# Combined-weight sums moved ahead and their DMAs to SyncE, and subtractions of the second layer moved from GpSimd to VectorE

**Trace summary.** The page is one execution under the profiler, slowest core; times in us unless marked ns, Lnnn a source line. Parts: engine busy times, 40 slices in busy tenths (PEclk is TensorE's granted clock), DMA queues, the critical chain, the costliest instruction groups (busy, mean ns, idle before and its releaser), DMA issues.

```text
span 1238.1 us, 15417 instructions
## 1 busy us (share of the span) xinstructions
PE 1142.4 (92%) x5018; PEld 917.5 (74%) x5018; DVE 929.4 (75%) x1280; ACT 637.0 (51%) x1081; POOL 653.7 (53%) x544
## 2 busy tenths in 40 slices
PE   9998828979899999998999998999999999899999
PEld 8877616757676877676877676787777688677898
DVE  6888925857878777887777787877688777777766
ACT  8855603435665445664444666444565544565322
POOL 4637765862566454466455357545357545356410
PEclk9999968989999999999999999999999999999999
DMA  9677556652223654223653322654222453332462
GB/s 375 211 242 262 183 162 193 187 201 102 103 102 92 164 153 137 73 98 102 154 153 136 103 73 98 151 152 140 102 102 69 132 153 136 104 124 89 125 170 84
DMA packets 135360, 176.12 MB, mean 142 GB/s; under 512 B 92400, under 2 KB 106864, under 8 KB 122480
## 3 DMA queue, kind: packets, MB, share of 16 engines
q0 software_dynamic: 20160, 124.79, 30.4%
q1 hardware_dynamic: 114688, 49.83, 14.6%
q10 hardware_dynamic: 432, 0.52, 0.1%
HBM read 147.98 MB, written 27.13 MB: 141 GB/s over the span
## 4 chain that ended last, share of the span: by engine, by line
PE 57%; DVE 19%; issue 8%; POOL 8%; ACT 6%; DMA 2%; SPq 0%; ACTq 0%; DVEq 0%; POOLq 0%
PE ring L2027 23%; PE out_acc L2009 9%; PE y_acc L2009 9%; PE ring L2112 6%; DVE h_lo L1717 3%; POOL w_in L899 2%; DVE act L1883 2%; PE y_acc L1940 2%; PE y_acc L2146 2%; DVE w_in L1733 2%; DVE x_ops L1634 2%; PE ring L2043 1%; POOL h_lo L884 1%; DVE w_in L1743 1%; DVE w_in L1728 1%
## 5 line engine op out<-in xcount | busy, mean ns | idle before, releaser
L2027 PE MATMUL ring<-x_ops,stream 128*128 128x512 f32 x1260 | 311.0, 393 | 26.6 <-issue 22.8
L2027 PEld LDWEIGHTS ring<-x_ops,stream 128*128 128x128 f32 x1260 | 238.3, 190 | 81.1 <-issue 23.5
L899 POOL TENSOR_TENSOR w_in<-w_in 128x512 f32<-128x512 f32 x100 | 155.1, 1551 | 243.0 <-DVE w_in L1728 242.6
L1717 DVE TENSOR_TENSOR h_lo<-act,h_hi 128x512 fp32r<-128x512 f32 x240 | 207.2, 863 | 67.9 <-ACT h_hi L1170 67.1
L2027 PE MATMUL ring<-y_ops,stream 128*128 128x512 f32 x840 | 216.3, 398 | 15.7 <-DVE y_ops L1768 11.6
L1156 ACT ACTIVATE act<-w_in 128x512 f32<-128x512 f32 x180 | 112.5, 633 | 220.7 <-POOL h_lo L884 119.3
L2009 PE MATMUL y_acc<-h_hi,wd 128*128 128x512 f32 x560 | 197.7, 400 | 18.3 <-DVE h_lo L1717 18.3
L1170 ACT CAST h_hi<-act 128x512 fp32r<-128x512 f32 x280 | 170.1, 622 | 82.2 <-DVE act L1872 41.9
L2009 PE MATMUL out_acc<-h_hi,wd 128*128 128x512 f32 x560 | 192.8, 394 | 16.7 <-POOL h_lo L884 10.3
L2027 PEld LDWEIGHTS ring<-y_ops,stream 128*128 128x128 f32 x840 | 154.9, 189 | 65.9 <-issue 21.2
L2009 PEld LDWEIGHTS y_acc<-h_hi,wd 128*128 128x128 f32 x560 | 105.2, 188 | 56.5 <-DVE h_lo L1717 33.8
(11 more groups left out here) (289 smaller groups left out, 1871.1 us busy)
## 6 DMA issues: line engine op xcount, KB each, us to landing
stream<-combined POOLq DMA_DIRECT2D x100, 1024.0 KB, 5.1
stream<-combined POOLq DMA_DIRECT2D x20, 512.0 KB, 4.4
combined<-wg SPq DMA_DIRECT2D x12, 512.0 KB, 8.1
combined<-wg POOLq DMA_DIRECT2D x12, 512.0 KB, 4.3
qk_in<-in_k_dram SPq DMA_DIRECT2D x9, 512.0 KB, 8.6
qk_in<-in_q_dram SPq DMA_DIRECT2D x9, 512.0 KB, 9.8
v_in<-in_v_dram SPq DMA_DIRECT2D x72, 64.0 KB, 2.4
combined<-wu SPq DMA_DIRECT2D x8, 512.0 KB, 5.6
```

Of the source, the lines that this page charges most:

```text
L899: nc.gpsimd.tensor_tensor(c22, u_sum[i % 2], t_sum, ALU.add).then_inc(c22_ready, 1)
L1717: nc.vector.tensor_tensor(h_lo[:, slot, :], act[:, curve_slot(i, k), :], f32(h_hi[:, slot, :]), ALU.subtract).then_inc(unit_lo[k], 1)
L2027: ins = nc.tensor.matmul(part_bank(i, part), streamed(group_base(p) + i, s, w_part, at), made[:, 0 if x_part else 1, OPERAND[part], :], st ...
```

**Starting point.**

| | us |
|---|---|
| median of 3 runs (lowest, highest) | 1240.96 (1239.03, 1242.14) |
| the profiled execution, its span | 1239.94, 1238.1 |
| busy: PE | 1142.4 (92%) |
| busy: DVE | 929.4 (75%) |
| busy: POOL | 653.7 (53%) |
| busy: ACT | 637.0 (51%) |
| chain that ended last, shares | PE 57%, DVE 19%, issue 8%, POOL 8%, ACT 6%, DMA 2% |
| one set of weight sums on POOL, 121.57 to 138.30 | 16.7, of which 8.3 arithmetic |
| gated groups, POOL's sum L899 from 408.06 to 445.46 | 7.5 each |

**Computes.**

```python
# N = 6016 tokens, C = 256, first layer 1536 wide, second layer 2048 wide, all float32
qn = q / (norm(q, axis=1) + 1e-06);  kn = k / (norm(k, axis=1) + 1e-06)
a = softmax(kn.T @ qn / tau)                      # 256 x 256
x = v @ a
xn = x / sqrt(mean(x * x, -1) + 1e-06) * rms_g
g = xn @ w_gate
y = (g * sigmoid(g) * (xn @ w_val)) @ w_out       # first layer, gated
h = y @ w_in2
out = (h - tanh(h)) @ w_out2                      # second layer
```

**Change tried.** It has four parts. The raw weight loads and the stores of the weight sums go from POOL's DMA queue to SP's, and eight sets (before: six) are summed before pair 1, two (before: four) in it. In the wide groups the subtraction of the tangent of block 1, the x differences of the next pair, and the low part of v go from POOL to DVE. The values of blocks 0 and 2 are made in the PSUM bank of P2 and P4 (`block_at`) and stay there until `low_block` has read them, so that P6 and P7 of the next group wait for `unit_lo[0]` and `unit_lo[2]`, in gated groups for `curve_ready[0]` and `unit_made[0]`. The cast and the low part of block 2 are made in the group itself, behind `next_x` on DVE.

```diff
+    EARLY_SETS = 8
+        def block_at(i, k):
+            if i >= G and k in (0, 2):
+                return part_bank(i, P2 if k == 0 else P4)
+            return act[:, curve_slot(i, k), :]
...
         def load_raw(eng, c):
+            if c < 2:
+                eng.wait_ge(bank_full, before(0, ("value", 2 * c + 1)) + 1)
+                eng.wait_ge(plain_stored[c], SET_DMAS)
+            elif c < EARLY_SETS:
+                eng.wait_ge(sums_stored[c - 2], SET_DMAS)
...
             store_plain(0)
+            load_raw(sp, 0)
             sp.wait_ge(unit_ready, RAW_UNITS)
             load_v(2, TILE)
+            store_plain(1)
+            load_raw(sp, 1)
             load_block(7)
-            store_plain(1)
...
             store_plain(4)
+            store_sums(0)
             load_block(10)
+            load_raw(sp, 2)
             store_plain(5)
+            store_sums(1)
             load_block(11)
+            load_raw(sp, 3)
...
-            for c in range(GV):
-                if c == 0:
-                    free_raw(1)
-                    load_raw(pool, 1)
+            for c in range(EARLY_SETS):
                 add_sums(c)
-                if 0 < c < GV - 1:
-                    free_raw(c + 1)
-                    load_raw(pool, c + 1)
                 split_sums(c)
-                pool.wait_ge(combined_ready, c + 1)
-                store_set(pool, c, 0, [sums_part(c, h) for h in range(2)], sums_stored[c])
             load_group(1, 0)
...
 # POOL, pair(p)
-                    if i == V_LOW_AT[0]:
-                        split_v(2 * p + 1, TILE if p < PAIRS else SHORT)
-                    if i == V_LOW_AT[1] and p < PAIRS:
-                        split_v(2 * p + 2, TILE)
...
                         nc.gpsimd.tensor_tensor(act[:, 3, :], c22, act[:, 3, :], ALU.subtract).then_inc(unit_made[3], 1)
-                        pool.wait_ge(curve_ready[1], unit_count(p, i, 1))
-                        nc.gpsimd.tensor_tensor(act[:, 1, :], c12, act[:, 1, :], ALU.subtract).then_inc(unit_made[1], 1)
-                        if g == 4 and p < PAIRS:
...
-                        if g == 5 and p < PAIRS:
...
...
# ACT, pair(p), wide groups
                         copy_p1(p, i)
-                        cast_block(p, i - 1, 2)
                         copy_p5(p, i)
...
-                        curve(p, i, 2, ACT.Tanh, c21)
+                        curve(p, i, 2, ACT.Tanh, part_bank(i, P4))
                         act_e.wait_ge(c12_ready, n)
                         curve(p, i, 1, ACT.Tanh, c12)
+                        cast_block(p, i, 2)
                         if p < PAIRS:
                             next_x(p, i - G)
...
# DVE, pair(p), wide groups
                         add_u(p, i)
-                        low_block(p, i - 1, 2)
                         add_t(p, i)
                         low_block(p, i - 1, 1)
-                        if p < PAIRS:
-                            next_x(p, i - G)
-                        else:
-                            last_x(i - G)
...
-                        nc.vector.tensor_tensor(slot, part_bank(i, P2), slot, ALU.subtract).then_inc(first_read, 1)
+                        nc.vector.tensor_tensor(part_bank(i, P2), part_bank(i, P2), slot,
+                                                ALU.subtract).then_inc(first_read, 1)
                     make_c21(p, i)
...
                         low_block(p, i, 0)
...
-                        nc.vector.tensor_tensor(act[:, 2, :], c21, act[:, 2, :], ALU.subtract).then_inc(unit_made[2], 1)
+                        nc.vector.tensor_tensor(part_bank(i, P4), part_bank(i, P4), act[:, 2, :],
+                                                ALU.subtract).then_inc(unit_made[2], 1)
+                        dve.wait_ge(curve_ready[1], unit_count(p, i, 1))
+                        dve.wait_ge(c12_ready, group_base(p) + i + 1)
+                        nc.vector.tensor_tensor(act[:, 1, :], c12, act[:, 1, :], ALU.subtract).then_inc(unit_made[1], 1)
+                        if p < PAIRS:
+                            next_x(p, i - G)
+                        else:
+                            last_x(i - G)
+                        low_block(p, i, 2)
...
# PE, pair(p)
-                        second = (curve_ready[0], n) if 0 < i < G else (first_read, wide_base(p) + max(i - G, 0))
-                        freed = {P1: (sum_u, n), P6: second, P5: (c12_ready, n), P7: (c21_ready, n)}
+                        if 0 < i < G:
+                            second, fourth = (curve_ready[0], n), (unit_made[0], gated_count(p, i - 1))
+                        else:
+                            second, fourth = (unit_lo[0], n), (unit_lo[2], wide_base(p) + max(i - G, 0))
+                        freed = {P1: (sum_u, n), P6: second, P5: (c12_ready, n), P7: fourth}
```

More of the change, by code:

```diff
@@ L134, in build @@
     SET_DMAS, RAW_DMAS = 32, 64
-    WIDE_SETS = UP2
-    GATED_SETS = GV
+    EARLY_SETS = 8
     set_place = [("gv", c) for c in range(GV)] + [("up2", c) for c in range(UP2)]
@@ L224, in build @@
         u_sum, t_sum = (w_slots[:, 0, :], w_slots[:, 1, :]), w_slots[:, 2, :]
-        c12, c21, c22 = w_slots[:, 3, :], w_slots[:, 4, :], w_slots[:, 5, :]
+        c12, c22 = w_slots[:, 3, :], w_slots[:, 5, :]
         x_t1, x_t3, x_t2, x_t4 = vt[:, 0, :], vt[:, 1, :], spare[:, 0, :], spare[:, 1, :]
@@ L337, in build @@
         raw_loaded = [sem(f"raw_loaded{n}") for n in range(2)]
-        raw_wide_loaded = [sem(f"raw_wide_loaded{n}") for n in range(2)]
         combine_step = sem("combine_step")
@@ L594, in sums_part @@
         def sums_part(c, h):
-            if c < GV:
+            if c < EARLY_SETS:
                 return wg0[:, c % 2, h, :]
@@ L623, in load_raw @@
         def load_raw(eng, c):
+            if c < 2:
[3 more added lines that the diff above has]
+                eng.wait_ge(sums_stored[c - 2], SET_DMAS)
             raw = sums_raw(c).rearrange("p (j q n) -> p j q n", j=2, q=4)
             for q in range(4):
-                eng.dma_start(raw[:, :, q, :], quarter_of(c, q)).then_inc(
-                    (raw_loaded if c < GV else raw_wide_loaded)[c % 2], 16)
+                eng.dma_start(raw[:, :, q, :], quarter_of(c, q)).then_inc(raw_loaded[c % 2], 16)
         block = ctx.enter_context(nc.Block())
@@ L714, in _ @@
             store_plain(4)
+            store_sums(0)
             load_block(10)
+            load_raw(sp, 2)
             store_plain(5)
+            store_sums(1)
             load_block(11)
+            load_raw(sp, 3)
             load_block(12)
             store_plain(6)
+            store_sums(2)
             load_block(13)
+            load_raw(sp, 4)
             load_block(14)
             store_plain(7)
+            store_sums(3)
+            load_raw(sp, 5)
+            store_sums(4)
             load_block(15)
+            load_raw(sp, 6)
             load_block(16)
             store_plain(8)
+            store_sums(5)
+            load_raw(sp, 7)
+            store_sums(6)
             store_plain(9)
+            store_sums(7)
             for c in range(GV, SETS):
@@ L730, in _ @@
             sp.wait_ge(bank_full, BANKS)
-            load_raw(sp, GV)
-            load_raw(sp, GV + 1)
+            sp.wait_ge(combined_ready, EARLY_SETS)
+            load_raw(sp, EARLY_SETS)
+            load_raw(sp, EARLY_SETS + 1)
             for p in range(1, PAIRS + 1):
@@ L737, in _ @@
                     store_tile(0, 0, out_rows, out_turned, 0)
-                    store_sums(GV)
-                    sp.wait_ge(sums_stored[GV], SET_DMAS)
-                    load_raw(sp, GV + 2)
+                    store_sums(EARLY_SETS)
                 else:
@@ L747, in _ @@
                 if p == 1:
[L748 to L752, removed]
+                    store_sums(EARLY_SETS + 1)
             store_pair(PAIRS, 0)
@@ L813, in add_sums @@
                 raw = sums_raw(c).rearrange("p (j q n) -> p j q n", j=2, q=4)
-                if c < GV:
-                    pool.wait_ge(raw_loaded[c % 2], RAW_DMAS * (c // 2 + 1))
-                else:
-                    pool.wait_ge(raw_wide_loaded[c % 2], RAW_DMAS * ((c - GV) // 2 + 1))
+                pool.wait_ge(raw_loaded[c % 2], RAW_DMAS * (c // 2 + 1))
                 for n, (into, a, b, op) in enumerate(((3, 2, 3, ALU.add), (2, 0, 2, ALU.subtract),
@@ L830, in split_sums @@
                                         ALU.subtract).then_inc(combined_ready, 1)
[L832 to L837, removed]
             def load_group(p, i):
@@ L843, in load_group @@
                     if n < 2:
-                        pool.wait_ge(sums_stored[GV - 2 + n], SET_DMAS)
+                        pool.wait_ge(sums_stored[EARLY_SETS - 2 + n], SET_DMAS)
                     else:
@@ L858, in load_group @@
                     stream_loaded[n % STREAMED], 16)
-            free_raw(0)
-            load_raw(pool, 0)
-            for c in range(GV):
-                if c == 0:
-                    free_raw(1)
```

(67 more changed lines are left out.)

**Effect.** Run time went up by 3.3%.

The changed kernel takes 1278.95 us (median of 4 runs, 1278.01 to 1288.86) against 1240.4 us before (median of 4 runs too): ratio 1.033, 95% interval 1.029 to 1.038. The profiled execution took 1288.86 us, the longest of the four, with a span of 1287.2 us, so its trace holds about 10 us more than the median run.

The account below looks back on a forecast made before the run. TensorE was taken to bound the steady part, with other engines deciding around the change when it goes on. 1241 - 13 + 39 = 1267 us; predicted 1265 us, 8 times in 10 between 1225 and 1290, slower 0.74.

Parts of the forecast that it names:

- The turn to pair 1: First tile to pair 1: moving raw loads and stores to SyncE's queue shortens TensorE's 22.83 us hole by only 7 us.
- the later wait for raw weights: After pair 1 begins: GpSimd's 8.80 us wait for raw weights shrinks, saving 6 us.
- a loop of 10.9 us: Second layer's eight groups per pair: P7 waits for the previous group's block 2 low part; about 10.9 us, before 11.5.
- The x work stands in the loop: Wide groups: VectorE's next-pair x operations before block 2's low part add about 2 us a group, 13 in all.
- 3 in the fifth: Fifth pair: some 3 us more, beside about 9 more for each of four pairs, 36.
- What GpSimd no longer slows: Wide groups: faster GpSimd and the removed x differences are already in the loop's 10.9 us, so no separate gain.
- The strongest way to the other side: Wide groups: VectorE makes block 2's low part in time; about 20 us gained, 1221 us; faster by over 0.3% given 0.2.

**Why the forecast was right in direction and short in size.**

The cause of the outcome: in the eight wide groups of each pair, the steps of the second layer in which PE makes products P1 to P7 and the other engines turn them into four blocks, VectorE makes the low part of block 2 last, behind its work for the next pair's x, and the next group's product P7 may not start before it, as that block lies in P7's PSUM bank. The group becomes a loop longer than PE's work. With the x work put back ahead of the first subtraction the kernel took 1237.9 us in place of 1279.0; with the blocks put back in SBUF and the banks freed early, 1254.4 us; with both, 1218.2 us. These two together are worth 60.8 us, as much as the loss that the weight sums' gain leaves to explain (1279.0 - 1218.5 = 60.4). Against it stands a gain of 22 us from the earlier weight sums: that part alone on the kernel before took 1218.5 us against 1240.1.

- "The turn to pair 1 gives 7 us, since SyncE's queue blocks on the sums' stores, and the later wait for raw weights 6: 13 us." The sign and both places were right; the first size was too small. The earlier weight sums alone gave 21.6 us. In their trace pair 1 began 11.9 us earlier, where 7 were counted, and its gated groups became 6.9 us shorter, where 6 were. The first tile ended 11 us later than before, at 177.4 us against 166.3, but the hole of 22.83 us was gone whole. In four variants of the changed kernel too pair 1 began 12 to 15 us earlier; the changed kernel's own profile, of an execution 10 us slower than the median, has a hole of 10.33 us and pair 1 only 5.9 us earlier. The last weight block's load was issued later, at 144.5 us against 127.56; that the stores ahead of it in the queue held the first tile up was not tested by itself.
- "The bank held until the low part is made closes a loop of 10.9 us." It did, at each step as forecast: in the profile P7, VectorE's sum, GpSimd's 3.5 us, two tangents and the operations of VectorE follow each other with no slack. The size was right as well: with the clock at 1.00, a wide group with three operations of x work 0.6 us apart took 12.74 us and one with four 13.34, which less these operations is 10.9.
- "The x work stands in the loop and adds 2 us a group, in all 9 us for each of four pairs and 3 in the fifth, 39 us." This is the term that was mis-sized: the part of the change in the groups cost 60.4 us. By the traces the wide groups of each of pairs 1 to 4 took 13.8 us more, and pair 5's 10.4 us more. From the second wide sum of a pair to the next pair's first took 93.9 us on the mean of pairs 1 to 4, where 90 were forecast: less seven loops of 10.9 that leaves 17.6 us for the x work (three or four operations in most groups, three long and six short ones in group 2, counted from 0) and for stretches at the lower clock. The forecast says 13 us for that work where it describes it, and adds 14. Pair 5 has less x work, but the loop itself holds there too: before, five of its seven groups took 10.2 to 10.6 us, with PE waiting under 0.1 us in them, and after, all but the first took 11.2 to 13.1. The forecast set 3 us for this pair without working them out.
- "What GpSimd no longer slows is in the figure already." Right: the x operands' low parts fell from 1.61 to 0.68 us each on the mean (those out of xt), and it did not help, since the x work had moved from the stretch where VectorE waits for GpSimd and ACT to where P7 waits for VectorE.
- "The strongest way to the other side: VectorE makes the low part in time, 1221 us." It did not happen; ahead of the second layer's products PE waited 63.9 us for low parts, at least 55 of them for that of block 2. But 1218 us is what the kernel takes once the two places are put back.
- The sum, 1241 - 13 + 39, came within 12 us of the measured time partly by luck: both terms were too small, and their errors go opposite ways. 21.6 in place of 13 and 60.4 in place of 39 make 1279.

The tangent of block 1, which gives the change its name, hardly matters: subtracted by GpSimd again, with the rest of the change in place, the kernel took 1283.2 us, within the noise of 1279.0.

**What to carry to other kernels.**

Before a buffer is given a later last reader, follow the loop that this closes: from the last reader to the next writer and around through every engine to the same reader. Any independent work queued ahead of that reader is then paid in full, while idle time elsewhere on the same engine (here 4.2 us a group) stays unused; put such work where its engine waits for another. A stretch that runs at PE's own pace needs its own term in the forecast: it loses the whole of what the loop is longer than PE's work.

**What the runs showed of the hardware.**

- VectorE's operations with both inputs in SBUF (128x512 float32) took 0.68 to 0.75 us with GpSimd idle. In the timelines of two variants (the x work ahead of the first subtraction; the subtraction of block 1's tangent given back to GpSimd) three of them took 1.78, 1.93 and 1.47 us beside a GpSimd operation of 1.3 us, and ended about 0.55 us after it. So an operation moved off GpSimd, or back to it, can change its neighbours on VectorE as much as it costs itself: with that subtraction given back, each group in which it drew out one operation of VectorE gained nothing, and the one in which it drew out none gained 0.6 us. With one input in PSUM sums were not drawn out: the 100 of line 1716 in the kernel after, 46 of them beside a GpSimd operation, took 683 to 697 ns. The low parts of the kernel after, by where the block lies (busy, mean ns):

```profile
L1700 DVE TENSOR_TENSOR h_lo<-act,h_hi 128x512 fp32r<-128x512 f32 x160 | 143.1, 894 | 47.0 <-ACT h_hi L1149 46.9
L1700 DVE TENSOR_TENSOR h_lo<-ring,h_hi 128x512 fp32r<-128x512 f32 x80 | 54.8, 684 | 0.6
```

  The Trainium skill, "SBUF — State Buffer", section "Who interferes with whom", states that a VectorE instruction with two SBUF inputs contends with a GpSimd instruction that reads SBUF, that the ports the two share are an exclusive lock, and that a VectorE instruction with at most one SBUF input (outside the two-port modes) does not contend; the ends 0.55 us behind GpSimd's and the sums of line 1716 agree. That the values in PSUM bought VectorE the 0.21 us between the two rows is not shown: none of the 80 low parts read from PSUM ran beside a GpSimd operation, and with the blocks back in SBUF and the x work ahead of the first subtraction, the low parts with GpSimd idle took 0.68 to 0.70 us all the same.
- The clock fell behind some of the short waits. In the kernel after, the granted clock was 1.00 from 364.5 to 377.2 us and 0.51, the 1.2 GHz level, from 377.3 to 380.6 us, right behind waits of PE of 2.54 us (before 364.56) and 1.94 us (before 377.28). Behind other waits as long it did not fall (2.56 us before 778.2). Eight matmuls took that stretch of 3.3 us, as against 42 in the 11.3 us after it, at 1.00. The step from this group's sum L899 to the next took 13.40 us, and 12.74 us in pairs 2 to 4, with the same operations and the clock at 1.00 throughout: the fall cost about 0.7 us. An estimate from the same comparison over all wide groups of pairs 1 to 4: falls of the clock made some 5 us of the loss. The windows of that stretch (columns: busy us and instructions of each engine, granted clock, DMA share, GB/s):

```profile
364.50:377.20 12.70, 10.79 (x45) 8.29 (x45) 7.95 (x15) 7.59 (x15) 4.72 (x4) 1.00 0.23 83
377.30:380.60 3.30, 3.30 (x8) 2.63 (x9) 1.81 (x3) 0.78 (x2) 0.76 (x1) 0.51 0.00 0
380.90:392.20 11.30, 9.66 (x42) 7.37 (x41) 7.29 (x12) 5.50 (x10) 3.67 (x4) 1.00 0.31 99
```

Over the whole span the mean granted clock was 0.985 before, 0.967 after, and 0.991 with both places put back.
